# Order of the steps at the turn of two layers: four steps of one batch in a row, four weights loaded twice

**Trace summary.** The page is one execution under the profiler, slowest core; times in us unless marked ns, Lnnn a source line. Parts: engine busy times, 40 slices in busy tenths (PEclk is TensorE's granted clock), DMA queues, the critical chain, the costliest instruction groups (busy, mean ns, idle before and its releaser), DMA issues.

```text
span 1451.5 us, 19389 instructions
## 1 busy us (share of the span) xinstructions
PE 1407.2 (97%) x7279; PEld 1237.6 (85%) x7279; DVE 785.5 (54%) x1525; ACT 520.9 (36%) x1160; POOL 493.5 (34%) x489
## 2 busy tenths in 40 slices
PE   6889899999999999999999999999999979999998
PEld 4667688898898898888898898898888868988887
DVE  6666356555545545545555555554554665566665
ACT  4665453333333333333333333233333444432321
POOL 3442352283233233233223324223323243442210
PEclk9999999999999999999999999999999999999999
DMA  5332011111101001001001111111111010110102
GB/s 120 87 68 52 0 54 34 30 29 44 30 30 44 29 30 44 30 30 44 30 30 44 30 30 37 37 30 40 34 29 31 29 30 15 44 44 30 30 1 87
DMA packets 72595, 55.92 MB, mean 39 GB/s; under 512 B 40240, under 2 KB 60720, under 8 KB 72496
## 3 DMA queue, kind: packets, MB, share of 16 engines
q1 hardware_dynamic: 72496, 54.62, 13.0%
HBM read 51.46 MB, written 3.15 MB: 38 GB/s over the span
## 4 chain that ended last, share of the span: by engine, by line
PE 91%; DVE 3%; ACT 3%; issue 1%; POOL 1%; DVEq 0%; ACTq 0%; POOLq 0%
PE bank L739 44%; PE bank L718 40%; PE bank L648 3%; PE bank L621 1%; PE bank L596 1%; ACT prob L940 1%; PE bank L675 1%; PE bank L656 1%; POOL x_lo L1355 0%; PE bank L630 0%; ACT pT L948 0%; ACT x_hi L859 0%; DVE part L1086 0%; DVE prob L1178 0%; DVE part L1102 0%
## 5 line engine op out<-in xcount | busy, mean ns | idle before, releaser
L1118 DVE SCALAR_TENSOR_TENSOR acc<-bank,gate,acc 128x512 f32<-128x512 f32 x336 | 252.2, 751 | 383.5 <-PE bank L739 383.5
L718 PE MATMUL bank<-x_hi,up_hi 128*128 128x384 f32 x1120 | 378.9, 338 | 8.9 <-POOL x_lo L1355 3.7
L739 PE MATMUL bank<-dn_hi,hid_lo 128*128 128x512 f32 x960 | 381.2, 397 | 0.0
L739 PE MATMUL bank<-dn_lo,hid_hi 128*128 128x512 f32 x960 | 379.3, 395 | 0.0
L718 PE MATMUL bank<-x_lo,up_hi 128*128 128x384 f32 x1120 | 378.6, 338 | 0.0
L718 PE MATMUL bank<-x_hi,up_lo 128*128 128x384 f32 x1120 | 375.9, 336 | 0.0
L739 PE MATMUL bank<-dn_hi,hid_hi 128*128 128x512 f32 x960 | 373.7, 389 | 1.9 <-DVE x_t L1050 1.0
L718 PEld LDWEIGHTS bank<-x_hi,up_hi 128*128 128x128 f32 x1120 | 211.5, 189 | 33.3 <-ACT part L900 4.8
L915 ACT ACTIVATE hid_hi<-part 128x384 fp32r<-128x384 f32 x192 | 100.8, 525 | 384.6 <-DVE part L1086 384.6
L718 PEld LDWEIGHTS bank<-x_lo,up_hi 128*128 128x128 f32 x1120 | 211.6, 189 | 21.0
L739 PEld LDWEIGHTS bank<-dn_hi,hid_lo 128*128 128x128 f32 x960 | 179.9, 187 | 38.2
(11 more groups left out here) (118 smaller groups left out, 1122.8 us busy)
## 6 DMA issues: line engine op xcount, KB each, us to landing
up_raw<-in_moe_w SPq DMA_DIRECT2D x32, 512.0 KB, 3.4
dn_raw<-in_moe_w SPq DMA_DIRECT2D x32, 512.0 KB, 3.6
up_raw<-in_moe_w_in SPq DMA_DIRECT2D x8, 512.0 KB, 3.6
dn_raw<-in_moe_w_out SPq DMA_DIRECT2D x8, 512.0 KB, 3.5
q_raw<-in_q SPq DMA_DIRECT2D x12, 256.0 KB, 4.0
k_raw<-in_k SPq DMA_DIRECT2D x12, 256.0 KB, 3.0
v_t<-in_v SPq DMA_DIRECT2D x12, 256.0 KB, 3.3
out<-acc SPq DMA_DIRECT2D x12, 256.0 KB, 2.0
```

The source lines that it names most:

```text
L718: i = raw.matmul(dst[:, 0:N], w[:, a, c, :], moving[:, m, c, :], start=(first and c == 0 and p == 0), stop=(c == 1 and p == 2), skip_group ...
L739: ins = raw.matmul(bank[D_BANKS[d % 2]][:, :], hid[:, 2 * j + half, cut], w[:, j, :], start=(j == 0 and p == 0), stop=(j == 1 and p == 2))
L1118: raw.scalar_tensor_tensor(acc[:, T, :], src, gate[:, T, x:x + 1], acc[:, T, :], ALU.mult, ALU.add).then_inc(dve_y, 1)
```

**Starting point.**

- median of 3 executions (lowest to highest): 1455.45 us (1453.98 to 1464.93)
- profiled execution, its own time / its span: 1453.29 us / 1451.5 us
- PE busy / weight loads: 1407.2 us (97%) / 1237.6 us
- DVE / ACT / POOL busy: 785.5 / 520.9 / 493.5 us
- share of PE in the chain that ended last: 91%
- granted clock, mean: 0.995
- L1306 POOL low part of a sum of up weights, 128x512: 1297 ns, x80
- L1365 POOL low part of a down weight, 128x512: 1294 ns, x80
- L1121 DVE add of a down tile, 128x512: 689 ns, x120

**Computes.**

```python
def _moe_ref(x, w_gate, w1, w2):              # x 1536x512, w1 8x512x1024, w2 8x1024x512
    ...                                       # P: gates, 1536x8
    for e in range(E):
        h = np.maximum(x @ w1[e], 0.0)
        ye = h @ w2[e]
        out += P[:, e:e + 1] * ye

def _moe2_ref(x, w_in, w_out):                # w_in 512x2048, w_out 2048x512
    h = x @ w_in
    r = np.maximum(h, 0.0)
    g = r * r
    return (g @ w_out)
```

**Patch.** In the last expert (x = 7) and in the first half of the dense layer (x = 8) the order of steps is now: four slices with batch 0, then slices 2, 3, 0, 1 with batch 1. Slices 2 and 3 are still in the two slots when batch 1 comes; slices 0 and 1 are loaded and split a second time, for x = 7 and for x = 8, so the list of weights `wids` has 44 entries instead of 40. Before, batches took turns in every slice, but for the last two slices of x = 7 and the first two of x = 8, where two steps of a batch stood in a row. The pieces that turn x (`second`) are now put only at the three main places of a step, begin one product later than before (`fresh`), and are spread over three to four steps. The rest of the diff is bookkeeping: the first and last step of a pair (x, b) are looked up instead of computed from f.

```diff
     for x in range(NX):
-
-        for f in range(0, FQ, 2):
-            if (x, f) in ((NE - 1, FQ - 2), (NE, 0)):
-                steps += [(x, g, b) for b in range(B) for g in (f, f + 1)]
-            else:
-                steps += [(x, g, b) for g in (f, f + 1) for b in range(B)]
+        if x in (NE - 1, NE):
+
+
+            steps += [(x, f, 0) for f in range(FQ)]
+            steps += [(x, f, 1) for f in (*range(FQ - 2, FQ), *range(FQ - 2))]
+        else:
+            steps += [(x, f, b) for f in range(FQ) for b in range(B)]
     STEPS = len(steps)
     wid, wids, last_step = [], [], {}
     for n, (x, f, b) in enumerate(steps):
-        if (x, f) not in wids:
+        if (x, f) not in wids[-2:]:
             wids.append((x, f))
-        wid.append(wids.index((x, f)))
+        wid.append(len(wids) - 1 - wids[::-1].index((x, f)))
         last_step[wid[n]] = n
     NW = len(wids)
+    first_of, last_of = {}, {}
+    for n, (x, f, b) in enumerate(steps):
+        first_of.setdefault((x, b), n)
+        last_of[x, b] = n
...
-        second = []
+        fresh, second = [], []
...
+            def product(j):
+                second.extend(fresh)
+                fresh.clear()
+                plan.append(("P", n, j))
+
             def tile(t):
                 if n > 1:
                     plan.append(("D", n - 1, t))
-                if n and steps[n - 1][0:2] == (NE - 1, FQ - 1) and t % 2:
-                    second.extend(turned_x(1, steps[n - 1][2], t // 2))
+                b1 = steps[n - 1][2]
+                if n and n - 1 == last_of[NE - 1, b1] and t % 2:
+                    fresh.extend(turned_x(1, b1, t // 2))
                 if scale:
                     plan.append(scale.pop(0))

             def spot(main):
-                if second:
+                if second and main:
                     plan.extend(second.pop(0))
...
-            if x == NE and f == 0:
+            if n == first_of.get((NE, b)):
                 while second:
                     plan.extend(second.pop(0))
-            plan.append(("P", n, 1))
+            product(1)
...
-        by_act = steps[n][0] in (0, NE) and steps[n][1] == 0
+        by_act = steps[n][0] in (0, NE) and n == first_of[steps[n][0], steps[n][2]]
...
-                    e.wait_ge(pe_p, p_n(last_up[NE - 1, b], 4))
+                    e.wait_ge(pe_p, p_n(last_of[NE - 1, b], 4))
```

More of the change, by code:

```diff
@@ L84, in build @@
     TILES = tuple(t for i in range(HALF) for t in (HALF + i, i))
-    last_up = {(x, b): n for n, (x, f, b) in enumerate(steps)}
     def turned_x(layer, b, i):
@@ L170, in plan_experts @@
                 x0, f0, b0 = steps[n - 2]
-                if x0 == 0 and f0 == FQ - 1:
+                if n - 2 == last_of[0, b0]:
                     scale = [("scale_first", b0 * QT + t) for t in TILES]
@@ L203, in plan_experts @@
             spot(True)
-            plan.append(("P", n, 5))
+            product(5)
             fill()
@@ L208, in plan_experts @@
             spot(False)
-            plan.append(("P", n, 2))
+            product(2)
             fill()
@@ L214, in plan_experts @@
             spot(True)
-            plan.append(("P", n, 6))
+            product(6)
             fill()
@@ L220, in plan_experts @@
                 plan.append(("D", 0, 4))
-            plan.append(("P", n, 7))
+            product(7)
             tail(2)
@@ L226, in plan_experts @@
             fill()
-            plan.append(("P", n, 3))
+            product(3)
             fill()
@@ L233, in plan_experts @@
                 plan.append(("D", 0, 5))
-            plan.append(("P", n, 4))
+            product(4)
             tile(5)
@@ L565, in sp @@
                     x, f, b = steps[s]
-                    if x == NX - 1 and f == FQ - 1:
+                    if s == last_of[NX - 1, b]:
                         T = b * QT + TILES[t]
@@ L1110, in take_y @@
                 e.wait_ge(pe_d, d + 1)
-                if x == 1 and f == 0:
+                if s == first_of[1, b]:
                     e.wait_ge(pool_first, b * QT + t + 1)
```

**Outcome.** New time over old: 1.0162, so slower.

The changed kernel takes 1484.07 us (median of 4 executions, 1475.04 to 1487.24), the kernel before 1458.4 us beside it (4 executions, 1453.98 to 1464.93). The ratio of the runs is 1.0162 with a 95% interval of 1.012 to 1.0203: slower, by some 24 us by the ratio and by 25.7 us between the medians.

The account below looks back on a forecast made before the run. The prediction took TensorE to bound the kernel, losing time only at the turn of layers. It summed 1455 - 16 (waits and clock removed) + 29 (late splits and clock) = 1468 us, range 1457 to 1477.

Parts of the forecast that it names:

- The turn's waits for x go: At the turn of layers, TensorE's waits for x_lo and for the transposes should go: 8.0 of 11.4 us.
- Nine late splits: Last weight split queued behind a step's last block: five steps in the squared layer, four in the last expert, 23 us.
- The clock falls after the long waits: After the long waits for late splits, the clock falls, costing some 1.3 us each, 6 us.
- 16 us are removed: At the turn of layers, 11.4 us of TensorE waits and about 5 us of lowered clock can be removed.
- Four more weights for ScalarE and GpSimd: Apart from the late splits, the work on four more weights is hidden, as are their loads.
- The strongest way to the other side: The late splits end under the last down product, only the turn's waits count, and the time is 1443 us.

**Why the prediction was wrong.**

The prediction forecast a slower kernel, +13 us at 1468 us with 1457 to 1477, and named the cause. The time was 1484.07 us, outside the range, with a ratio of 1.0162 (1.012 to 1.0203). The direction and the mechanism held; the size was half. Slower by over 1% had been given a chance of 0.43, less than the 0.50 for a time within 1%.

The main cause of the outcome: in a run of four steps of one batch a weight is used in one step, where before most weights were used in two steps in a row. Its split into high and low parts falls into the single step ahead of its use, and in nine steps the last piece of it was queued behind the step's last block of hidden values. TensorE waited 24.9 us for it, nine times, and the clock that fell behind the five long waits cost 11.0 us. All of this lies at the turn of the two layers, steps 56 to 73 of 80, which took 327.73 instead of 303.42 us. With the start of a load no longer taking a place among the six, so that this one split moved ahead, and with nothing else altered, the kernel took 1442.23 us: 1.1% faster than the kernel before instead of 1.6% slower.

Point by point:

- *The turn's waits for x go, 8.0 of 11.4 us.* Right. The waits of the products for x and those of the transposes that turn x are gone after. The prediction gave this to the order of steps; with the late splits moved ahead and the pieces that turn x placed as before the change, 4.2 us of waits of the transposes returned, so about half of it belongs to the later placement.
- *Nine late splits, 5 x 3.7 + 4 x 1.1 = 23 us of waits.* Right in number and in place, and nearly in size: 5 waits of 4.14 us on average and 4 of 1.05 us. Two waits for ScalarE, 1.6 us in all, were not forecast.
- *The clock falls after the long waits, some 1.3 us each, 6 us.* This is the term that was mis-sized. Behind the five waits of 3.9 to 4.4 us the granted clock of 6 us was 0.50 to 0.72, which cost 1.5 to 2.8 us each and 11.0 us in all. The prediction gave no row for its 1.3 us; in the kernel before, two such stretches lost 1.7 us (behind a wait of 3.41 us) and 1.5 us (behind one of 2.25 us), so even its rows would have given some 8 us for five. The level is one of two, 1.2 and 2.4 GHz: matmuls of 384 columns start every 0.32 us there and every 0.17 us elsewhere. "TensorE: Matmul & The Clock Gate" of the Trainium skill, Part 1, "What's actually happening", gives the clock these two states; the spacing of the matmuls here agrees.
- *16 us are removed.* Too much by about 1.5: 11.4 us of waits and 3.2 us of clock, where the prediction took some 5 from the mean clock of 60 us, in which PE was also idle (busy for 49.48 us).
- *Four more weights for ScalarE and GpSimd are otherwise hidden, as are their loads.* Right: with all of them in place and the split early, the turn is 11.1 us shorter than before.
- *The strongest way to the other side, 1443 us, if the late splits end under the last down product.* It did not come about, but its price was near: with the late splits moved ahead, the turn was 11.1 us shorter than before, where this way took 12 us off 1455. That the time itself, 1442.23 us, falls within 1 us of it is luck, since the kernel before ran at 1458.58 us beside it.

The sum of the turn by the prediction's terms is 24.9 + 1.6 + 11.0 - 11.4 - 3.2 = 22.9 us of the 24.3 us measured there, against 13 forecast. The clock alone accounts for 6.8 of the missing 11 us (5 us more after, 1.8 us less before). Outside the turn, another 3 us are the median of the kernel before, 1458.4 us beside the changed one, where the prediction started from 1455.

**What to carry to other kernels.**

When an order of work lets an operand be used once instead of twice, its preparation has half the time, even if the engines that prepare it are a third busy; look for the one item that falls behind the last dependent work of the step, since in a queue walked in order it inherits that work's whole chain. Price a wait of the limiting engine with what the clock does behind it, as a range: here waits of about 4 us cost 1.5 to 2.8 us more, and waits of about 2 us cost 1.5 us or nothing. A change that looks bad as a whole can hold a good one: with the late splits moved ahead both in the old order and in the new one, the new order with its later placement of the pieces that turn x made the turn 5.7 us shorter (297.97 to 292.28 us).

**What the runs showed of the hardware.**

The clock's fall does not follow the wait in proportion, and the length of the wait alone does not settle it. In the changed kernel four waits of 1.05 us left the granted clock at 1.00, and five of 3.9 to 4.4 us gave 0.50 to 0.72 over the next 6 us. Around 2 us it went both ways: a wait of 2.25 us gave 0.72 in the kernel before, and left 1.00 when that kernel had its one late split moved ahead, while a wait of 1.99 us in the same execution gave 0.72. With the changed kernel's late splits moved and x turned as before the change, a wait of 2.39 us left 1.00. The first of the long ones, 3.91 us, was followed by five matmuls started within 0.83 us before the starts went to 0.32 us apart, while behind the wait of 4.08 us the starts were at half rate from the first matmul on. No run here shows what decides it.

The attention stage, with the same code everywhere, ended (with the first four steps) at 226.2 to 233.1 us in six profiled kernels; the granted clock over its first 160 us was 0.99 in the kernel before and 0.95 in the slowest of them. No run here shows what sets it. It is why the medians were compared by the stretch of the turn as well.
